# Two orders in which GpSimd splits the second MLP's weights

## The diff under test

The list of tiles ends in another order. Before, all 16 input tiles of the second MLP come first and then its 16 output tiles. Now come the input tiles 0 to 4, and then one output tile and one input tile in turn (output 0, input 5, output 1, input 6, ..., output 10, input 15), and the output tiles 11 to 15 at the end. Loads, raw buffers and the counts that TensorE waits for follow from the list. The waits of each tile for the first MLP's last use of its buffer stay as they are.

```diff
         HALF = FT // 2
+        LEAD_W = 5
         W_ORDER = [(0, f) for f in range(HALF)]
         for f in range(HALF):
             W_ORDER += [(1, f), (0, HALF + f)]
-        W_ORDER += [(1, f) for f in range(HALF, FT)] + [(m, f) for m in (2, 3) for f in range(FT)]
+        W_ORDER += [(1, f) for f in range(HALF, FT)] + [(2, f) for f in range(LEAD_W)]
+        for f in range(FT):
+            W_ORDER += [(3, f)] + [(2, LEAD_W + f)] * (LEAD_W + f < FT)
```

## The computation

```python
x = attn_out.transpose(0, 2, 1, 3).reshape(B * S, H * D)     # 1536 x 512
# first MLP
h = x @ w_in; h2 = h * h; h3 = h2 * h
P = a[0] + a[1] * h + a[2] * h2 + a[3] * h3
Q = 1.0 + abs(b[0]) * abs(h) + abs(b[1]) * h2
x = (P / (Q + 1e-06)) @ w_out
# second MLP
h = np.maximum(x @ w_in_2, 0.0)
out = (h * h) @ w_out_2
```

## The kernel as it stood

| | before |
|---|---|
| median of 3 runs (lowest, highest) | 699.67 us (695.67, 701.52) |
| span of the profiled execution | 697.7 us |
| TensorE busy | 657.7 us, 94% |
| VectorE busy | 468.5 us, 67% |
| ScalarE busy | 331.5 us, 48% |
| GpSimd busy | 200.2 us, 29% |
| chain that ended last | TensorE 65%, VectorE 27%, ScalarE 3% |
| splits of the second MLP's input tiles | GpSimd, first begins at 329.7 us, last at 414.1 us |
| splits of the second MLP's output tiles | GpSimd, first begins at 416.1 us, last ends at 456.4 us |

### Profiler output for the unedited kernel

One profiled execution on the slowest core, in us unless ns is written; L12 is line 12 of the kernel. 1 busy time (PEld: TensorE's weight loads), 2 busy tenths in 40 slices (PEclk: granted clock), 3 DMA queues, 4 the chain that ended last, 5 costly groups with the idle time before them and its releaser, 6 DMA issues.

```text
span 697.7 us, 9037 instructions
## 1 busy us (share of the span) xinstructions
PE 657.7 (94%) x3252; PEld 552.2 (79%) x3252; DVE 468.5 (67%) x871; ACT 331.5 (48%) x614; POOL 200.2 (29%) x187
## 2 busy tenths in 40 slices
PE   3899898998799999999999998999999999999998
PEld 3888888986578888888877775788888888888886
DVE  5989999859999989998899999622223222232222
ACT  3556657744567767777566663311122111221112
POOL 5945474199920000000433349910000000000000
PEclk9889999999999999999999999999999999999999
DMA  7855665343310000000111113200001000010001
GB/s 161 196 126 122 155 145 107 84 121 99 98 47 0 1 0 1 1 0 1 46 57 47 49 46 94 88 0 1 1 0 62 0 1 1 0 62 0 1 1 60
DMA packets 49404, 36.29 MB, mean 52 GB/s; under 512 B 15056, under 2 KB 39632, under 8 KB 49360
## 3 DMA queue, kind: packets, MB, share of 16 engines
q1 hardware_dynamic: 49360, 35.71, 19.6%
HBM read 32.56 MB, written 3.15 MB: 51 GB/s over the span
## 4 chain that ended last, share of the span: by engine, by line
PE 65%; DVE 27%; ACT 3%; issue 2%; SPq 1%; DMA 1%; POOL 1%; DVEq 0%; ACTq 0%; POOLq 0%
PE ps L533 28%; PE ps L573 19%; PE ps L551 11%; DVE qs L877 4%; DVE pv L884 4%; DVE g_lo L941 3%; PE ps L475 3%; DVE qs L880 3%; DVE pv L869 2%; DVE p_sb L840 2%; DVE pv L867 2%; PE ps L439 2%; DVE ss_sb L848 1%; DVE ss_sb L905 1%; ACT g_hi L719 1%
## 5 line engine op out<-in xcount | busy, mean ns | idle before, releaser
L966 DVE TENSOR_TENSOR g_lo<-pv,g_hi 128x512 fp32r<-128x512 f32 x48 | 34.0, 708 | 183.0 <-ACT g_hi L753 183.0
L533 PE MATMUL ps<-x_hi,wi_hi 128*128 128x512 f32 x384 | 150.4, 392 | 0.0
L533 PE MATMUL ps<-x_hi,wi_lo 128*128 128x512 f32 x384 | 150.1, 391 | 0.0
L533 PE MATMUL ps<-x_lo,wi_hi 128*128 128x512 f32 x384 | 149.8, 390 | 0.0
L551 PE MATMUL ps<-g_hi,wo 128*128 128x512 f32 x384 | 131.8, 405 | 13.6 <-DVE g_lo L941 12.9
L573 PE MATMUL ps<-wo,g_hi 128*128 128x512 f32 x384 | 126.1, 391 | 0.0
L753 ACT ACTIVATE g_hi<-pv 128x512 fp32r<-128x512 f32 x48 | 30.3, 632 | 196.2 <-PE ps L573 192.4
L551 PEld LDWEIGHTS ps<-g_hi,wo 128*128 128x128 f32 x384 | 74.0, 193 | 35.9 <-DVE g_lo L941 10.2
L533 PEld LDWEIGHTS ps<-x_lo,wi_hi 128*128 128x128 f32 x384 | 72.7, 189 | 15.4
L533 PEld LDWEIGHTS ps<-x_hi,wi_lo 128*128 128x128 f32 x384 | 72.3, 188 | 15.2
L533 PEld LDWEIGHTS ps<-x_hi,wi_hi 128*128 128x128 f32 x384 | 72.3, 188 | 14.9
(11 more groups left out here) (88 smaller groups left out, 1047.2 us busy)
## 6 DMA issues: line engine op xcount, KB each, us to landing
raw<-in_w_in_dram SPq DMA_DIRECT2D x32, 256.0 KB, 2.6
raw<-in_w_out_dram SPq DMA_DIRECT2D x32, 256.0 KB, 2.6
k_raw<-in_k_f_dram SPq DMA_DIRECT2D x22, 256.0 KB, 4.7
q_raw<-in_q_f_dram SPq DMA_DIRECT2D x22, 256.0 KB, 5.5
v_sb<-in_v_t_dram SPq DMA_DIRECT2D x12, 256.0 KB, 3.4
out_dram<-raw SPq DMA_DIRECT2D x12, 256.0 KB, 2.6
k_raw<-in_k_f_dram SPq DMA_DIRECT2D x4, 128.0 KB, 2.9
q_raw<-in_q_f_dram SPq DMA_DIRECT2D x4, 128.0 KB, 3.0
```

What stands on the lines that cost most here:

```text
L533: last = nc.tensor.matmul(ps[:, bank, :], wt[:, f, w], xt[:, d, t], start=(k == 0), stop=(k == 3 * KT - 1))
L966: nc.vector.tensor_tensor(g_lo[:, n % 2, :], pv[:, n % 2, :], fl(g_hi[:, n % 2, :]), ALU.subtract).then_inc(glo2_done, 1)
```

## Timing with the edit

Change in run time: +0.75%.

| | before | after |
|---|---|---|
| median of nine runs each | 699.67 us | 705.01 us (701.87 to 705.52) |
| ratio | | 1.0075, 95% interval 1.0054 to 1.0095 |
| span of the profiled execution | 697.7 us | 702.7 us |
| TensorE waiting for g_lo, from 320 us to the end | 4.8 us | 11.3 us |
| first input split of the second MLP begins | 329.73 us | 329.36 us |

The kernel is 0.75% slower. The last three lines place all of it: the time up to the first split is 0.4 us shorter, the time behind the last g_lo 0.1 us shorter, and between these two points it rose from 107.67 to 113.14 us, by 5.47 us. The following sections speak of this stretch, "from the first split to the last g_lo", and of the time "from the first split to the end of the span" (368.0 us before, 373.3 us after); both leave out what the attention part varies by from one run to the next.

What follows compares the result with a forecast made beforehand. VectorE and TensorE bind almost equally at the first MLP's end; with splits VectorE binds. Steps 68.3, pairs 24, single splits 2.5, less about 1, make 93.8 us against 85.8, 8 more: 707.5 us, range 702 to 714.

Steps and rivals of the forecast that it cites:

- main cause: End of the first MLP: GpSimd's splits stretch VectorE operations, and seven more fall where VectorE binds; 8 us more.
- That VectorE needs 4.88 us a step by itself: End of the first MLP: undisturbed step of 5.46 us less VectorE's idle 0.6 us, about 4.88; 14 steps make 68.3 us.
- That one split a step costs 0.8 us: First MLP, one input tile split per step: contention with GpSimd costs VectorE about 0.8 us, steps of 5.69 us.
- That a pair costs 2.0 us: First MLP, output and input tile back to back: one cheap split, one at burst price; twelve pairs cost 24 us.
- the burst's: Before the change, second-weight splits from 416 us: some eight cost 8.6 us, over 1 us each.
- That three single splits at the end cost 2.5 us: After the twelve pairs, before the first MLP ends: three more single splits cost VectorE 2.5 us.
- The sum: Stretch from 351.6 to 437.4 us, 85.8 us before: steps, pairs and single splits less TensorE's lead give 93.8, 8 more.
- TensorE's lead: End of the first MLP: TensorE's lead absorbs about 1 us of the added time.
- That what leaves the second MLP was free there: Second MLP, where TensorE binds: the splits moved out of it were free there; in the first they are not.
- The other side, that the second split of a pair would cost nothing: First MLP, strongest case for not slower: 14 steps at 5.69 take 79.7 us, 6 less; kernel 693.5 us.
- The risk from TensorE's clock: Risk upward: granted clock, 0.83 where TensorE waited most, could be lowered again by repeated waits; no size given.

## Looking back

### Why the prediction was right, and where its terms were off

The prediction said slower, 707.5 us with a range from 702 to 714, and 705.01 us was measured. It gave a chance of 0.58 to slower by over 1% and 0.38 to within 1%; the measured 0.75% lies in the second. Its mechanism held; the price of a pair of splits was put too high, and part of that was offset by another error. Its main cause, that splits of output tiles hold up VectorE in the stretch of the first MLP that VectorE binds, was tested from several sides.

**The main cause.** VectorE ends each step of the first MLP with g_lo, the low part of the activation, and TensorE waits for it. The changed order lets 15 output splits begin ahead of the first MLP's last g_lo, where the order before let 9. A split is a copy and a subtraction on GpSimd that read SBUF; while one runs, a VectorE operation with two SBUF operands doesn't get on. A VectorE operation that took 0.75 us undisturbed took 1.67 us beside the output tile's subtraction. The first MLP's step then takes VectorE 6.51 us, where TensorE would need 5.46 us, and TensorE's waits for g_lo rise from 4.8 to 11.3 us. Between the first split and the last g_lo the trace gained 5.47 us, elsewhere nothing. The durations account for it: from the split of input tile 4 to the last g_lo, VectorE's operations took 18.4 us more than undisturbed in the kernel before and 24.1 us in the kernel after, 5.7 us more, and this stretch grew by 5.5 us. Less that excess, the stretch is 67.2 to 67.6 us in both kernels and in each variant of the changed one. With the output tiles' splits cut to one column, loads and waits kept, the kernel took 692.09 us; with them turned into memsets, which read nothing but are also shorter (1.5 us a tile against 2.7), 693.02 us.

**That VectorE needs 4.88 us a step by itself.** This was an estimate: the step of 5.46 us, less the 0.6 us for which VectorE was idle in it. In a kernel with 22 of the 32 splits held back until the first MLP's last g_lo, VectorE ran undisturbed while it still had steps to catch up on, and its first operation with a PSUM operand came round in 4.89 us (406.71 to 411.60 us). The term held.

**That one split a step costs 0.8 us.** It held: in the kernel before, the one operation of the step that was stretched took 1.34 and 1.67 us in turn for 0.68 us, 0.66 and 0.99 us more.

```profile
386.61 1.34 DVE L877 SCALAR_TENSOR_TENSOR qs<-qs,qa 128x512 f32<-128x512 f32 x1
...
392.16 1.67 DVE L877 SCALAR_TENSOR_TENSOR qs<-qs,qa 128x512 f32<-128x512 f32 x1
```

**That a pair costs 2.0 us.** This was the term mis-sized most. A pair is one input tile's and one output tile's split back to back. It measured 1.63 us (6.51 less 4.88) in ten steps, 1.7 and 2.3 us in the other two, so twelve pairs came to about 20.3 and not 24 us. I took the first split of a pair at its price when alone (0.8 us) and the second at the burst's (1.2 us). The second measured 1.21 us. But in the longer step the first split shifted: its copy began beside g_lo and took 1.03 instead of 0.62 us, its subtraction began 0.07 us ahead of the operation with the PSUM operand instead of 0.15 and 0.50 us behind it in turn, and ended earlier under the next. It then cost 0.42 us and not 0.8. What a split costs hangs on its place in the step, and a place found at one pace isn't kept at another.

**That three single splits at the end cost 2.5 us.** They cost more: beside the last three output splits, g_lo took 1.75, 1.78 and 1.71 us instead of 0.69, and the operation ahead of it 1.09 and 1.10 us instead of 0.75 in the first two, 3.9 us in all. They were priced as input splits, whose subtraction begins beside the PSUM operations; these came directly behind the last pair or behind a "down" group, and so with both parts beside operations of two SBUF operands. This error of 1.4 us offset part of the 3.7 us by which the pairs had been priced too high; that the forecast came as near as it did owes something to that luck.

**The sum.** Predicted for the stretch from input tile 4 to the last g_lo were 93.8 us; 91.3 us were measured (351.19 to 442.50 us), 85.8 before. 8 us more had been forecast, 5.5 us came in the trace and 5.3 us in the medians. By its terms: 14 steps at 4.88 us make 68.3, the pairs 20.3, the single splits 3.9, together 92.5 us; what is left, 1.2 us, is what the prediction put at 1 us for TensorE's lead.

**That what leaves the second MLP was free there.** It held. The time behind the last g_lo is 260.3 us before and 260.2 us after. In the order before, with fifteen output splits held until the last g_lo, the kernel took 691.97 us, 1% less than before: the whole burst then lies in the second MLP and TensorE doesn't wait for it.

**The other side, that the second split of a pair would cost nothing** (693.5 us), did not come, but its condition is real. With the input tiles' subtractions set to begin with VectorE's two PSUM operations, and the output tiles held back, an input split cost VectorE only 0.29 us, the operation behind it went from 1.34 or 1.67 us down to 0.69, and the kernel took 690.24 us. The changed order just doesn't reach that place with both subtractions: the two PSUM operations together last 1.4 us, and one subtraction of 1.3 us fills them.

**The risk from TensorE's clock** did not show. The trace of before has a granted clock of 0.83 in the stretch from 420 to 430 us: it stood at 0.50 (1.2 and not 2.4 GHz) from 424 to 427 us, behind TensorE's longest wait, 2.6 us. The trace after has 1.00 from 330 to 440 us, where the longest wait was 2.1 us. The dip cost the kernel before nothing that shows: VectorE was busy for 9.89 of these 10 us, so it had work all the while. It made TensorE's matmuls longer and its next wait shorter, so the 4.8 us of waiting before would have been more without it.

**What stays open.** Of the two kernels whose input tiles' subtractions wait for a g_lo (690.24 and 689.78 us, with 15 and with 22 splits held back until the last g_lo), the runs can't tell which is faster. Whether pairs could be placed so that the changed order costs nothing is open too; no kernel tried to place both subtractions of a pair. That the copy costs 0.3 us is shown by a kernel in which it ran alone on the output tiles (steps of 5.86 us, 694.35 us), and the subtraction's larger share by its counterpart (6.23 us, 699.12 us).

### What to carry to other kernels

Background work on GpSimd isn't free because GpSimd is idle: before spreading it evenly, look in each stage for whether VectorE binds there and whether its operations have two SBUF operands. Here a burst behind the stage that VectorE binds was 1% faster than the order before, and the even spread through that stage 0.75% slower. Where such work has to run beside VectorE, make it begin with the VectorE operations that read PSUM: one wait on the semaphore of the operation ahead of them was enough, and it brought a split's cost from about 0.8 to 0.29 us.

### What the runs showed of the hardware

- A VectorE operation with two SBUF operands that begins while a GpSimd operation reads SBUF ends about 0.55 us behind it, whatever its own start (0.52 to 0.57 us for every stretched operation of the first MLP's steps, from 325 to 445 us, in all twelve traces; none with a PSUM operand was stretched there): in the kernel after, L887 ended at 375.60 us, 0.56 us behind the subtraction (375.04), L880 at 372.87, 0.54 behind 372.33, and L883 at 373.89, 0.53 behind the copy's end at 373.36. The operation itself takes 0.69 us, so most or all of it waits and little is shared. The Trainium skill calls the pair of ports that VectorE and GpSimd share an exclusive lock for the whole instruction (SBUF — State Buffer, "Who interferes with whom"); these rows agree.
- It works in the other direction too, and what counts is what VectorE runs when the GpSimd operation begins. In the same twelve traces GpSimd's copy takes 0.62 us when VectorE is then idle or in an operation with a PSUM operand, and mostly 1.06 us (0.62 to 1.17) when it is in one with two SBUF operands; its subtraction takes 1.30 us in the first case and 1.6 us (up to 1.8) in the second.
- GpSimd's memset of 128x1024 took 0.96 us, and the VectorE operation with two SBUF operands that ran inside that time took its usual 0.69 us.
